# A long convolution by two-step transforms, with the two transform lengths swapped

## The edit

The positions are split as 90 times 128 instead of 128 times 90. Stage 1 now contracts over 90 and has 180 columns, stage 2 contracts over 128 with 180 columns, stage 3 has 256 columns. In stage 4 the data become the weights and the table becomes the moving operand, four products of 90 columns per part, so that the result has 128 positions on the partitions as before. The taps lie with 90 on the partitions, share the buffer of the convolution's result, and go through a DRAM tensor; each pair loads its taps from there instead of having ScalarE copy them. The filter takes four groups per step in 16 steps instead of three in 15. `x` is loaded a second time in another layout (`xn`), and the rows are numbered accordingly afterwards.

```diff
-N1, N2 = 128, 90
+N1, N2 = 90, 128
...
-QA = B * N2
+QA = B * N1
...
-GRP = 3
+GRP = 4
...
+        tap_rows = nc.dram_tensor("tap_rows", (N1, PAIRS, 2, N2), F32, kind="Internal").ap()
...
-        taps = side[:, 0:N2 * D].rearrange("p (n d) -> p n d", d=D)
+        taps = big[0:N1, 0:N2 * D].rearrange("p (d n) -> p n d", n=N2)
+        positions = big[:, N2 * D:N2 * D + N // 2]
...
+                sp.wait_ge(tap_kept, steps)
+                some = PAIRS // len(taps_out)
+                for k, done in enumerate(taps_out):
+                    sp.dma_start(tap_rows[:, k * some:(k + 1) * some],
+                                 big[0:N1, k * some * 2 * N2:(k + 1) * some * 2 * N2].rearrange(
+                                     "p (i c n) -> p i c n", c=2, n=N2)).then_inc(done, 16)
...
                 def load_uv(i, r):
                     wait(sp, u_split, i - 1)
                     sp.dma_start(us[:, r, 0:4], xc[:, bass.ds(i, 1)].squeeze(1)).then_inc(x_in[r], 16)
+                    sp.dma_start(us[:, r, 4:6], tap_rows[:, bass.ds(i, 1)].squeeze(1)).then_inc(t_in[r], 16)
                     wait(sp, gated, i)
...
+                sp.wait_ge(taps_out[0], 16)
                 for i in range(6):
                     load_uv(i, i % 2)
                     if i >= 4:
                         load_xe(i - 4)
+                for done in taps_out:
+                    sp.wait_ge(done, 16)
...
-                def stage_taps(i, r):
-                    wait(act, u_split, i - 1)
-                    nc.scalar.activation(us[:, r, 4:6, :],
-                                         taps[:, :, bass.ds(2 * i, 2)].rearrange("p n d -> p d n"),
-                                         ACT.Copy).then_inc(staged, 1)
-                    act.wait_ge(staged, i + 1)
+                def split_u(i, half, r):
+                    act.wait_ge(t_in[r], 16 * half + 16)
...
-                        o = bank[0:N2, b, :].rearrange("p (a t k) -> p a t k", a=2, t=2)[:, :, t, :]
+                        o = bank[:, b, 0:2 * HALF].rearrange("p (a t k) -> p a t k", a=2, t=2)[:, :, t, :]
...
-                    pe.matmul(o[:, 0:256], const("f2_c"), z[:, 0:256], start=True, stop=False)
+                    pe.matmul(o[:, re], const("f2_c"), z[:, re], start=True, stop=False)
...
-                    o = bank[:, 7, 0:4 * N2]
-                    pe.matmul(o, const("f4_c"), wb[:, r, 0].rearrange("p s n -> p (s n)"),
-                              start=True, stop=False)
-                    pe.matmul(o, const("f4_ns"), wb[:, r, 1].rearrange("p s n -> p (s n)"),
-                              start=False, stop=True).then_inc(s4_done, 1)
+                    for c in range(4):
+                        o = bank[:, 7, c * N1:(c + 1) * N1]
+                        pe.matmul(o, wb[:, r, 0, c, :], const("f4_c"), start=True, stop=False)
+                        mm = pe.matmul(o, wb[:, r, 1, c, :], const("f4_ns"), start=False, stop=True)
+                    mm.then_inc(s4_done, 1)
...
-                    sums(parts(N2, SLOT[f"z{j}"]), (z[:, 0:256], z[:, 256:512]), 256,
+                    sums(parts(P, SLOT[f"z{j}"]), (z[:, 0:HALF], z[:, HALF:2 * HALF]), HALF,
                          False).then_inc(z_ready, 1)
...
-                    sums(parts(P, SLOT[f"w{j}"]), w, 2 * N2, True).then_inc(w_ready, 1)
+                    sums(parts(N1, SLOT[f"w{j}"]), w, 2 * N2, True).then_inc(w_ready, 1)
```

More of the change, by code:

```diff
@@ L74, in dft_tables @@
     t["win"] = np.where(s < S, win, np.float32(0))
-    t["inval"] = np.stack([np.where(s < S, 0, 100)] * B, 1).reshape(N1, QA)
+    t["inval"] = np.concatenate([np.where(s < S, 0, 100).T] * B, 1)
     t["padding"] = np.concatenate([np.full((P, 1), np.array(int(NOWHERE), np.int32).view(np.float32)),
@@ L99, in invert_tables @@
     number = np.tile(np.repeat(np.arange(Q), SIDE), (P, 1))
-    mark = (1 + np.arange(N1)[:, None] / N1) * 2.0 ** (np.arange(QA)[None] - QA // 2)
+    mark = (1 + np.arange(P)[:, None] / P) * 2.0 ** (np.arange(QA)[None] - QA // 2)
     return {"number": number, "mark": mark}
@@ L135, in wait, with build @@
     eng.wait_ge(sem, n)
-def build(nc, xc, vc, post, hw1, hw2, gates, w1a, w2a, w1b, w2b, ctab, btab, itab, out, places, bplaces):
+def build(nc, xc, vc, xn, post, hw1, hw2, gates, w1a, w2a, w1b, w2b, ctab, btab, itab, out, places, bplaces):
     ctx = ExitStack()
@@ L167, in build @@
         middle = Space(nc, low + 2 * weight_bytes)
-        big = middle.take("big", [P, B * N2 * ROW])
+        big = middle.take("big", [P, QA * ROW])
         behind_big, behind_weights = middle.at, low + 3 * weight_bytes
@@ L194, in build @@
         hid_done, hid_kept, tap_done, tap_kept = sem("hid_done"), sem("hid_kept"), sem("tap_done"), sem("tap_kept")
-        GN = GRP * P
+        GN = GRP * N1
         steps = N2 // (2 * GRP)
@@ L199, in build @@
         hw1_s, hw2_s = sb("hw1_s", [P, P], stack=filt), sb("hw2_s", [P, 2 * D], stack=filt)
-        LOADS = 5
+        LOADS = 4
+        taps_out = [sem(f"taps_out{k}") for k in range(4)]
         positions_in = [sem(f"positions_in{k}") for k in range(LOADS)]
@@ L209, in _ @@
                 for k in range(LOADS):
-                    sp.dma_start(big[:, k * part:(k + 1) * part], post[:, k * part:(k + 1) * part]).then_inc(
+                    sp.dma_start(positions[:, k * part:(k + 1) * part], post[:, k * part:(k + 1) * part]).then_inc(
                         positions_in[k], 16)
@@ L224, in hidden @@
                     wait(pe, hid_kept, g - 1)
-                    pe.matmul(bank[:, r, 0:GN], hw1_s[:, :], big[:, g * GN:(g + 1) * GN],
+                    pe.matmul(bank[:, r, 0:GN], hw1_s[:, :], positions[:, g * GN:(g + 1) * GN],
                               start=True, stop=True).then_inc(hid_done, 1)
@@ L231, in project @@
                     for j in range(GRP):
-                        mm = pe.matmul(bank[:, 2 + 2 * r + j // 2, j % 2 * 256:j % 2 * 256 + 256],
-                                       hid[:, r, j * P:(j + 1) * P], hw2_s[:, :], start=True, stop=True)
+                        mm = pe.matmul(bank[0:N1, 2 + 2 * r + j // 2, j % 2 * 256:j % 2 * 256 + 256],
+                                       hid[:, r, j * N1:(j + 1) * N1], hw2_s[:, :], start=True, stop=True)
                     mm.then_inc(tap_done, 1)
@@ L258, in keep @@
                     w = const("win")[:, at].rearrange("p (h j) -> p h j", h=2).unsqueeze(3).broadcast_to(
-                        [P, 2, GRP, D])
-                    got = bank[:, 2 + 2 * r:4 + 2 * r, :].rearrange("p b n -> p (b n)")[:, 0:2 * GRP * D]
+                        [N1, 2, GRP, D])
+                    got = bank[0:N1, 2 + 2 * r:4 + 2 * r, :].rearrange("p b n -> p (b n)")[:, 0:2 * GRP * D]
                     nc.vector.tensor_tensor(taps[:, at, :].rearrange("p (h j) d -> p h j d", h=2),
@@ L270, in build @@
         gated = sem("gated")
-        staged = sem("staged")
+        t_in = [sem("t_in0"), sem("t_in1")]
         u_hi, u_split = sem("u_hi"), sem("u_split")
@@ L278, in build @@
         prod_kept = sem("prod_kept")
[L280 to L285, removed]
-        tmp = sb("tmp", [P, 3, 2, 512], stack=conv)
[L287 to L292, removed]
+        conv = Space(nc, low)
+        us = sb("us", [N1, 2, 6, N2], stack=conv)
+        vs = sb("vs", [N1, 4, N2], stack=conv)
+        xe = sb("xe", [P, 4, N1], stack=conv)
+        uparts = sb("uparts", [N1, 2, 2, 6, N2], F32R, stack=conv)
+        f1_parts = sb("f1_parts", [N1, 2, 2 * N1], F32R, stack=conv)
+        tmp = sb("tmp", [P, 3, 2, 512], stack=conv)
+        zb = sb("zb", [P, 2, 3, 4 * N1], stack=conv)
+        yb = sb("yb", [P, 2, 2, 4 * N1], stack=conv)
+        wb = sb("wb", [N1, 2, 2, 4, N2], stack=conv)
+        hs = sb("hs", [P, 2, 2, 2, N1], stack=conv)
+        assert conv.at <= low + 2 * weight_bytes
+        HALF = 2 * N1
         MID = PAIRS - 4
@@ L348, in body @@
                     if on(i, known, 0) and not (isinstance(i, int) and i == PAIRS - 1):
-                        stage_taps(i + 1, 1 - r)
+                        split_u(i + 1, half + r, 1 - r)
                     if on(i, known, 1):
@@ L354, in body @@
                         nc.scalar.activation(hs[:, 1 - r].rearrange("p a c k -> p (a c k)"),
-                                             bank[0:N2, 2, :], ACT.Copy).then_inc(spectrum, 1)
+                                             bank[:, 2, 0:2 * HALF], ACT.Copy).then_inc(spectrum, 1)
                 nc.scalar.activation(f1_parts[:, 0, :], const("f1"), ACT.Copy).then_inc(f1_hi, 1)
-                stage_taps(0, 0)
+                split_u(0, 0, 0)
                 skewed(act, body)
@@ L381, in stage2 @@
                         wait(pe, spec_mul, 2 * k - 2 + j)
-                    o, z = bank[0:N2, 2 + j, :], zb[:, r, j, :]
-                    pe.matmul(o[:, 0:256], const("f2_c"), z[:, 0:256], start=True, stop=False)
[L384 to L387, removed]
+                    o, z = bank[:, 2 + j, :], zb[:, r, j, :]
```

(43 more changed lines are left out.)

8 lines of the change are left out of this document (4 added, 4 removed).

## The program it belongs to

```python
def _attn_ref(x, v, pos_emb, w1, w2):
    h_filt = np.maximum(pos_emb @ w1, 0.0) @ w2 * np.exp(-0.01 * pos)[:, None]
    u = x * v
    L = 2 * S
    Uf = np.fft.rfft(u, n=L, axis=1)
    Hf = np.fft.rfft(h_filt, n=L, axis=0)
    y = np.fft.irfft(Uf * Hf[None, :, :], n=L, axis=1)[:, :S, :]
    return x * y

def reference(...):
    x = _attn_ref(...).reshape(B * S, D)
    x = _moe_ref(x, ...)      # 8 experts, 128 -> 1024 -> 128, the best one for each row
    return _moe2_ref(x, ...)
```

## Where the time went without the edit

| quantity | value |
|---|---|
| time, median of three runs | 2213.64 us |
| the profiled execution's own time | 2211.84 us |
| its span | 2210.0 us |
| TensorE busy, whole span | 93% |
| VectorE, GpSimd busy, whole span | 75%, 60% |
| TensorE busy between 310 and 510 us | 200.00 of 200 us, 1128 matmul records |
| GpSimd busy there | 196.36 us |
| VectorE busy there | 169.91 us |
| ScalarE busy there | 28.64 us |
| granted TensorE clock there | 1.00 |
| first matmul of the convolution | 44.65 us |

### Profiler output for the unedited kernel

How to read it: one execution, slowest core, us unless ns; L and a number is a source line. 1 busy time by engine, 2 the same in 40 slices (tenths; PEclk the granted TensorE clock), 3 DMA queues, 4 the chain that set the end, 5 groups by cost and what they waited for, 6 DMA issues and landing times.

```text
span 2210.0 us, 37642 instructions
## 1 busy us (share of the span) xinstructions
PE 2051.5 (93%) x11012; PEld 1688.2 (76%) x11012; DVE 1646.6 (75%) x3538; ACT 971.2 (44%) x1655; POOL 1318.1 (60%) x1554
## 2 busy tenths in 40 slices
PE   7999999999999894699999999988399999999996
PEld 5888888888888653588888888877378888888896
DVE  3888888888888659677777777766577777777785
ACT  2111111111111060376676667666266566566674
POOL 1999999999999630436666667554313333333342
PEclk8999999999999995699999999999799999999998
DMA  3111111111111144111111111112701111111110
GB/s 105 46 50 50 50 50 50 50 50 51 51 51 51 61 192 135 36 27 42 42 42 42 43 42 41 36 33 29 211 20 43 45 47 44 45 48 42 35 42 18
DMA packets 96260, 120.85 MB, mean 55 GB/s; under 512 B 14942, under 2 KB 83682, under 8 KB 95362
## 3 DMA queue, kind: packets, MB, share of 16 engines
q1 hardware_dynamic: 75330, 81.72, 12.6%
q0 software_dynamic: 18624, 36.51, 6.1%
q10 hardware_dynamic: 2176, 1.07, 0.2%
HBM read 82.42 MB, written 38.71 MB: 55 GB/s over the span
## 4 chain that ended last, share of the span: by engine, by line
PE 50%; DVE 2%; ACT 2%; issue 2%; SPq 1%; DMA 0%; POOL 0%; ACTq 0%; DVEq 0%; POOLq 0%
PE bank L1204 8%; PE bank L1206 8%; PE bank L1205 8%; PE bank L1539 7%; PE bank L1541 7%; PE bank L1540 7%; PE bank L1242 2%; PE bank L1199 1%; SPq L1156 1%; PE bank L1534 1%; PE bank L1576 1%; DVE w2s L1679 1%; ACT ht L1615 1%; ACT w2s L1604 1%; DVE w2s L1363 0%
## 5 line engine op out<-in xcount | busy, mean ns | idle before, releaser
L1522 POOL DMA_INDIRECT out<-orow,xg_b x194 | 194.9, 1005 | 423.5 <-DVE orow L1688 371.9
L1357 DVE SCALAR_TENSOR_TENSOR ht<-bank,ht 128x512 fp32r<-128x512 f32 x388 | 266.9, 689 | 171.5 <-ACT ht L1294 166.1
L1667 DVE SCALAR_TENSOR_TENSOR ht<-bank,ht 128x512 fp32r<-128x512 f32 x388 | 259.1, 685 | 150.1 <-ACT ht L1615 143.9
L1615 ACT ACTIVATE ht<-bank 128x512 fp32r<-128x512 f32 x388 | 229.0, 599 | 216.0 <-PE bank L1541 216.0
L1177 POOL DMA_INDIRECT regions<-srow,place_a x194 | 193.0, 995 | 205.4 <-DVE place_a L1448 160.3
L1294 ACT ACTIVATE ht<-bank 128x512 fp32r<-128x512 f32 x388 | 230.9, 596 | 185.1 <-PE bank L1206 181.7
L1167 POOL DMA_INDIRECT xg_a<-token_rows,pick x194 | 220.6, 1137 | 148.9 <-issue 148.6
L344 ACT ACTIVATE uparts<-us 128x540 fp32r<-128x540 f32 x64 | 41.9, 654 | 589.1 <-PE bank L373 482.5
L436 DVE TENSOR_TENSOR tmp<-bank,consts 90x512 f32<-90x512 f32 (+1 forms) x320 | 197.6, 618 | 50.0 <-POOL yb L520 37.0
L519 POOL TENSOR_TENSOR side<-tmp 90x256 f32<-90x256 f32 (+1 forms) x320 | 212.6, 665 | 17.6 <-DVE tmp L438 13.0
L520 POOL TENSOR_TENSOR side<-tmp 90x256 f32<-90x256 f32 (+1 forms) x320 | 212.5, 664 | 0.0
(11 more groups left out here) (235 smaller groups left out, 5394.8 us busy)
## 6 DMA issues: line engine op xcount, KB each, us to landing
us<-xc SPq DMA_DIRECT2D x64, 180.0 KB, 2.5
vs<-vc SPq DMA_DIRECT2D x64, 180.0 KB, 2.3
xe<-xc SPq DMA_DIRECT2D x64, 180.0 KB, 2.3
xg_b<-regions SPq DMA_DIRECT2D x41, 260.0 KB, 2.8
token_rows<-big SPq DMA_DIRECT2D x3, 2580.0 KB, 8.2
w_parts<-w1a SPq DMA_DIRECT2D x8, 512.0 KB, 6.9
w_whole<-w2a SPq DMA_DIRECT2D x8, 512.0 KB, 7.9
w_next<-w1b SPq DMA_DIRECT2D x8, 512.0 KB, 10.2
```

The lines of the kernel that those rows point to most:

```text
L1357: V.scalar_tensor_tensor(ht[:, 1, cols], bank[:, g % 4, :], 0.0, ht[:, 0, cols].bitcast(F32), ALU.max, ALU.subtract).then_inc(hid_lo, 1)
L1615: nc.scalar.activation(ht[:, 0, 512 * g:512 * g + 512], bank[:, g % 4, :], ACT.Relu).then_inc(hid_hi, 1)
L1667: V.scalar_tensor_tensor(ht[:, 1, cols], bank[:, g % 4, :], 0.0, ht[:, 0, cols].bitcast(F32), ALU.max, ALU.subtract).then_inc(hid_lo, 1)
```

## Measured

The edit cost 3.3% of the run time.

The changed kernel takes 2285.93 us (median of four, 2284.65 to 2286.8) against 2213.46 us of the kernel before on the same chip: 1.0327 times, 95% interval 1.0309 to 1.0345, or 72 us more.

What follows compares the result with a forecast made beforehand. TensorE or GpSimd was taken to pace the convolution; 26 us gained over the pairs against 25 to 28 us lost at the start nearly cancel, giving slightly slower, 2216 us, range 2175 to 2440 us.

Steps and rivals of the forecast that it cites:

- The start: Before the first pair: taps' DRAM write and return about 19 us, longer filter 6 to 9 us, together 25 to 28 us.
- The gain in the turns: Convolution's 64 pairs: 0.4 us saved a pair from shorter TensorE and GpSimd work, 26 us in all.
- The waiting time: Convolution pair of 10.9 us: TensorE without idle time, GpSimd 98% busy, either may set the pace; no engine-to-engine wait counted.
- Stage 1, mis-sized: First transform's 18 products on TensorE, scaled by columns: 2.2 to 1.6 us a pair, within a total of 10.2 to 10.5.
- A tail that did not occur: First transform's rounded-float products at 180 columns: four passes, 18 of 0.3 us, pair 14 us, time about 2435 us.

## Looking back

### Why the forecast's direction held and its sum did not

The forecast was 2216 us, slightly slower than before, from a start that costs 25 to 28 us and turns that give 26 us back. Measured were 2285.93 us. The start came out close, at 32 us. The gain in the turns never came, and the turns lost 40 us instead. So the direction held by luck: it was the small remainder of two terms, and one of them had the wrong sign. That the time lies inside the stated range, 2175 to 2440 us, is luck as well, for the upper part of the range was meant for another cause, which did not occur.

**Main cause.** The swap gives TensorE no less work in a turn, and it takes work out of that part of the turn that runs beside VectorE's longest stretch. A turn of the loop grew from 10.98 to 11.65 us. By the starts of its records TensorE's own work stayed at 10.98 and 10.93 us: stages 1 and 2, with 180 columns instead of 256, save 0.42 and 1.40 us, and stages 3 and 4 cost 1.00 and 0.77 us more. The growth is a wait: once in each turn TensorE goes on 0.72 us late, because VectorE has not finished. Over 64 pairs this makes the 40 us. The other 32 us of the 72 lie ahead of the first pair.

**The waiting time.** The prediction took TensorE or GpSimd for the pace, saw that both get less to do, and put the time that one engine waits for another at nothing. It left out the order in which they follow each other. Between the end of stage 4 and the third of the three groups of stage 1, TensorE does two groups of stage 1 and two of stage 2. Meanwhile VectorE does the final product, four operations of the third rotation and two of the next pair's first rotation, which the third group needs. These rows of VectorE are one such stretch, first of the kernel before, then of the changed one:

```profile
405.15 0.53 DVE L436 TENSOR_TENSOR tmp<-bank,consts 128x360 f32<-128x360 f32 x1 [0.57 <-POOL yb L520]
...
406.64 0.68 DVE L438 TENSOR_TENSOR tmp<-bank,consts 90x512 f32<-90x512 f32 x1
```

```profile
404.30 0.83 DVE L505 TENSOR_TENSOR big<-bank,xe 128x180 f32 x2 [0.34 <-PE bank L415]
...
407.78 0.52 DVE L447 TENSOR_TENSOR tmp<-bank,consts 128x360 f32<-128x360 f32 x1
```

Before, TensorE's part took 5.08 us (402.29 to 407.37 us of the trace). VectorE's took 4.37 us (from 402.95), 0.57 us of it a wait for GpSimd, and ended at 407.32, just in time. After, TensorE's part would take 3.8 us without the wait, 1.3 us less. VectorE's takes 4.0 us without a pause (404.30 to 408.30), only 0.4 us less, and it cannot begin before stage 4 has ended. From there the turn is a closed chain: 4.0 us of VectorE, then the third group with its products (0.74 and 1.25 us), stage 3 (3.45), stage 4 (1.71), and about 0.5 us of hand-overs. So the time that the other groups of stages 1 and 2 save is turned into waiting, and the time that stages 3 and 4 cost is paid in full.

With the third rotation cut from 512 to 384 columns (and the spectrum's copy moved ahead on ScalarE, which alone changed nothing: 2288.64 us) VectorE's stretch became 0.5 us shorter, the turn fell by the same 0.5 us to 11.1 us, and the kernel took 2259.12 us. That the stretch's length holds TensorE is thus shown. Reordering was no cure: with half of the third rotation moved behind the next first rotation the turn became 12.0 us, because GpSimd's sums and VectorE's own split, which hang on it, came later. Which order of the same work would avoid the wait was not found.

**Stage 1, mis-sized.** The step was to scale TensorE's stages by their columns, stage 1 from 2.2 to 1.6 us among them, and to put the last stage's 16 short records at 1.4 to 1.7 us, which left 10.2 to 10.5 us of work for TensorE. Measured were 10.9 us. Stage 4 came out at the upper end, at 1.71 us, but stage 1 at 2.23 us. Its matmuls start 0.11 us apart with 180 columns, and stay 0.11 us apart when they are cut to 88 columns. Each has a load of 128 weight columns before it. In the kernel before, 256 columns streamed behind a load of 90 weight columns, 0.12 us apart. Stage 4's records, with data as 128-column weights for 90 moving columns, also stand 0.11 us apart. The Trainium skill, page "TensorE: Matmul & The Clock Gate", section "LDWEIGHTS (loading the stationary operand)", puts a weight load at the number of weight columns over 1.2 in ns, which for 128 columns gives 107 ns as an estimate; this trace's 0.11 us agrees. A least distance common to all matmuls is not the reason: at 1141 us of the changed kernel's trace two bfloat16 matmuls of 8 columns, with 128 weight columns too, start 0.03 us apart. But no run has a short float32 matmul with fewer weight columns, so no run isolates the load as the cause: it is the reading that fits. Stage 2 at 180 columns (about 0.305 us a product) and stage 3 at 256 came out close to the columns' share.

**A tail that did not occur.** The range reached up to 2440 us because the prediction feared that the `float32r` products of stage 1, with under 256 columns, might cost four passes, 0.3 us each. With 180 columns they start 0.11 us apart, and with 88 as well.

**The start.** The step put 19 us on the write of the taps and 6 to 9 us on the longer filter. The filter's end moved by 8.5 us, and leaving out the way through DRAM brought 18.6 us alone, and 17.9, 19.9 and 19.6 us where VectorE's order, ScalarE's or both were changed as well. These two terms were right, by their causes too. The remaining few of the 32 us come from the first pair's longer loads, gating multiply and splits: without the way through DRAM its first matmul still came at 56.66 us instead of 44.65 us, more than the longer filter explains.

### What to carry to other kernels

When a change makes one engine's operations shorter, look at what the next engine does between the same two hand-overs: time saved opposite a stretch that does not shrink is turned into waiting, and time added elsewhere in the loop is paid in full. Count a short matmul by its weight load as well as by its columns; here `float32r` matmuls with 128 weight columns stood 0.11 us apart whether 180 or 88 columns followed. A round trip through DRAM ahead of a loop costs its bytes in front of the first loads as well, since they land behind it: 18 to 20 us for 5.9 MB here.

### What the runs showed of the hardware

VectorE's split, which reads and writes SBUF alone, takes 0.95 us when GpSimd is idle (at 75.65 us, before the first sums). It takes 1.2 to 1.4 us when one sum of GpSimd is in its way, and 2.42 us when three follow each other: with the spectrum's copy first it began at 401.42, three sums ran at their usual 0.55 us to 403.0, and it ended at 403.84, while the fourth sum took 1.28 us. The Trainium skill, page "SBUF — State Buffer", section "SBUF: two separate sides", says that a VectorE operation with two SBUF inputs and a GpSimd operation that reads SBUF take their shared port pair as an exclusive lock, for the whole instruction; these spans agree with that. So of the 1.6 us of waiting that the exchange on ScalarE removed from VectorE, over 1 us came back as this wait.

With the new VectorE order and stage 1 at 88 columns, TensorE stood idle 0.93 and 0.77 us in two turns in a row, and in the next 12 us its granted clock was 0.57, near the lower of its two levels (1.2 of 2.4 GHz). The window view of that run (columns as above):

```profile
262.00:274.00 12.00, 11.23 (x76) 10.18 (x75) 8.81 (x19) 1.20 (x2) 10.26 (x16) 1.00 0.19 54
274.00:286.00 12.00, 12.00 (x47) 10.96 (x46) 8.47 (x16) 1.20 (x2) 9.92 (x16) 0.57 0.18 54
```

Ten turns of 13.4 to 16.4 us stand in that run between 110 and 710 us, where others take 12, and its mean clock between 110 and 310 us is 0.93, and 0.90 between 510 and 720. The kernel took 2335.91 us, against 2306.66 us with the new VectorE order alone, where only four turns took 13.5 to 13.7 us. What brings the fall stays open: pauses of 0.91 to 0.92 and 0.76 to 0.77 us stood in eleven turns in a row of the same run, from 358 to 490 us, at a granted clock of 1.00. The changed kernel itself keeps a clock of 1.00 in these stretches.
